# A gated network's two input products by Strassen's seven block products

**Profile.** How to read it: one execution, slowest core, us unless ns; L and a number is a source line. 1 busy time by engine, 2 the same in 40 slices (tenths; PEclk the granted TensorE clock), 3 DMA queues, 4 the chain that set the end, 5 groups by cost and what they waited for, 6 DMA issues and landing times.

```text
span 633.0 us, 10533 instructions
## 1 busy us (share of the span) xinstructions
PE 609.6 (96%) x3282; PEld 494.9 (78%) x3283; DVE 273.9 (43%) x657; ACT 264.3 (42%) x503; POOL 102.2 (16%) x203
## 2 busy tenths in 40 slices
PE   8899999988999999998999999999999999999995
PEld 6677666767888888886888888888888888888884
DVE  7688888784464455455437311121111121111110
ACT  4688887555564565565455111132111122111112
POOL 7244334510001000104005000004000002000002
PEclk9899999999999999999999999999999999999998
DMA  8899788567856765766704000003000001000001
GB/s 237 262 290 267 234 258 245 203 205 278 300 176 188 262 214 166 240 243 249 296 34 133 1 1 0 1 4 129 0 0 0 0 0 66 0 0 0 0 0 66
DMA packets 37434, 83.06 MB, mean 131 GB/s; under 512 B 3104, under 2 KB 14496, under 8 KB 37024
## 3 DMA queue, kind: packets, MB, share of 16 engines
q0 software_dynamic: 13552, 55.09, 25.0%
q1 hardware_dynamic: 23856, 27.65, 14.8%
HBM read 65.37 MB, written 17.36 MB: 131 GB/s over the span
## 4 chain that ended last, share of the span: by engine, by line
PE 77%; DVE 8%; ACT 4%; DMA 4%; issue 3%; POOL 1%; DVEq 0%; ACTq 0%; POOLq 0%; SPq 0%
PE wide L642 14%; PE wide L644 14%; PE wide L643 14%; PE bank L642 9%; PE bank L644 9%; PE bank L643 9%; DVE score L1149 3%; ACT prob L894 2%; PE wide L744 2%; DMA k_sb<-k_in 2%; DMA raw<-wab_in 2%; PE bank L703 1%; DVE wbuf L1234 1%; PE wide L681 1%; DMA slot_x<-x_sorted 1%
## 5 line engine op out<-in xcount | busy, mean ns | idle before, releaser
L644 PE MATMUL wide<-ffn_xT,wbuf 128*128 128x512 f32 x288 | 112.0, 389 | 0.0
L642 PE MATMUL wide<-ffn_xT,wbuf 128*128 128x512 f32 x288 | 112.0, 389 | 0.0
L643 PE MATMUL wide<-ffn_xT,wbuf 128*128 128x512 f32 x288 | 112.0, 389 | 0.0
L1343 DVE TENSOR_TENSOR prod<-wide,a_sb 128x512 f32<-128x512 f32 x36 | 24.9, 691 | 195.4 <-ACT a_sb L1008 195.4
L1008 ACT ACTIVATE a_sb<-wide 128x512 f32<-128x512 f32 x36 | 21.5, 597 | 187.4 <-PE wide L644 187.4
L1234 DVE TENSOR_TENSOR wbuf<-raw,wbuf 128x2048 f32 (+1 forms) x36 | 80.9, 2288 | 37.0 <-ACT wbuf L917 36.0
L917 ACT ACTIVATE wbuf<-raw 128x2048 f32 (+1 forms) x36 | 67.0, 1907 | 19.4 <-issue 7.1
L644 PEld LDWEIGHTS wide<-ffn_xT,wbuf 128*128 128x128 f32 x288 | 54.1, 188 | 11.2
L643 PEld LDWEIGHTS wide<-ffn_xT,wbuf 128*128 128x128 f32 x288 | 54.1, 188 | 11.2
L642 PEld LDWEIGHTS wide<-ffn_xT,wbuf 128*128 128x128 f32 x288 | 54.1, 188 | 11.2
L894 ACT ACTIVATE prob<-score,negmax 128x256 f32<-128x256 f32 x96 | 47.8, 501 | 21.5 <-DVE negmax L1149 21.5
(11 more groups left out here) (188 smaller groups left out, 1023.1 us busy)
## 6 DMA issues: line engine op xcount, KB each, us to landing
raw<-w_in POOLq DMA_DIRECT2D x12, 2048.0 KB, 9.7
raw<-w_in POOLq DMA_DIRECT2D x16, 512.0 KB, 5.9
raw<-wab_in POOLq DMA_DIRECT2D x3, 2048.0 KB, 10.3
k_sb<-k_in SPq DMA_DIRECT2D x12, 448.0 KB, 6.6
slot_x<-x_sorted SPq DMA_DIRECT2D x17, 257.0 KB, 2.7
y_sorted<-slot_y SPq DMA_DIRECT2D x16, 257.0 KB, 6.6
y_sorted<-zeros SPq DMA_DIRECT2D x12, 257.0 KB, 4.8
q_sb<-q_in SPq DMA_DIRECT2D x12, 256.0 KB, 5.0
```

The lines of the kernel that those rows point to most:

```text
L642: nc.tensor.matmul(out, left[0], right[0], start=first, stop=False)
L643: nc.tensor.matmul(out, left[0], right[1], start=False, stop=False)
L644: return nc.tensor.matmul(out, left[1], right[0], start=False, stop=last)
L1343: V.tensor_tensor(prod[:, f % 2, :], ab_ps[f % 2][1], a_sb[:], ALU.mult).then_inc(s_g, 1)
```

**Timings so far.**

| what | value |
| --- | --- |
| median of 3 runs | 633.49 us (632.84 to 635.42) |
| profiled execution, its own time | 634.83 us |
| its span in the profile | 633.0 us |
| TensorE matmul busy | 609.6 us (96%) |
| TensorE weight load busy | 494.9 us (78%) |
| VectorE busy | 273.9 us (43%) |
| ScalarE busy | 264.3 us (42%) |
| GpSimd busy | 102.2 us (16%) |
| VectorE busy from 390 to 470 us | 15.19 of 80 us |
| ScalarE busy from 390 to 470 us | 16.01 of 80 us |
| TensorE granted clock from 390 to 470 us | 1.00 |

**Task.**

```python
def _moe2_setup():
    n_tokens, d_model, d_ff = (1536, 512, 1536)
...
def _moe2_ref(x, w_a, w_b, w_out) -> np.ndarray:
    a = x @ w_a
    b = x @ w_b
    return (a * b @ w_out).astype(np.float32)
...
def reference(**kwargs):
...
    x = np.ascontiguousarray(attn_out.transpose(0, 2, 1, 3)).reshape(B * S, H * D)
    x = _moe_ref(x=x, **moe_kwargs)
    return _moe2_ref(x=x, **moe2_kwargs)
```

**Change tried.** The gated network now takes two groups of 768 tokens. In a group, the tokens split into two halves of 384, the contraction into two halves of 256, and a and b of one block of 128 hidden columns are the two column halves of the weight block. So [a b] of a block is a 2 by 2 block product, and it is made from seven products (Strassen's, in Winograd's form) of 256 x 384 tokens with 256 x 128 weights, each as three matmuls on high and low parts. VectorE makes four sums of the token parts once a group, four sums of the weight parts in every block, and puts the seven products together (u2, u3, c21, c22, c12) through one ScalarE copy and two PSUM banks. The weights of a block are now split into high and low parts in every block of either group, as seven operands, and no longer once ahead of the stage. The output has six accumulators in place of four, filled one block behind. Also in the change: other places in SBUF, and a smaller mixed piece (the last third of w_out with the first two blocks of w_a and w_b).

The core of the diff (TensorE, ScalarE's and VectorE's loops, VectorE's and ScalarE's helpers):

```diff
-CHUNK = 512
-NCHUNK = NTOK // CHUNK
-CT = CHUNK // P
+GROUPS = 2
+CT = T // GROUPS
+TOK = CT * P // 2
+BLOCKS = GROUPS * KF2
+PART7 = 2 * P
...
-        ab_ps = [(half[0], half[1]), (half[2], half[3])]
-        acc_ps = pb
+        acc_ps = [bank[:] for bank in pb] + half[0:2]
+        work_ps = half[2:4]
...
+            def part(b, i, bank, fresh, done):
+
+                pe.wait_ge(s_wlo, 7 * b + i + 1)
+                pe.wait_ge(s_xlo, 7 * (b // KF2) + i + 1)
+                for k in range(2):
+                    w = tuple(w_op[b % 2][:, i, m, k * P:(k + 1) * P] for m in range(2))
+                    x = tuple(x_op[i][:, m, k, :] for m in range(2))
+                    for left, right in ((0, 0), (0, 1), (1, 0)):
+                        last = nc.tensor.matmul(bank[:, 0:TOK], w[left], x[right], start=fresh and not (k or left or right),
+                                                stop=done and k == 1 and left == 1, skip_group_check=True)
+                last.then_inc(s_p, 1)
+
+            def accumulate(b, js):
+
+                f, g = b % KF2, b // KF2
+                m, o = (0, f * DM) if f < 8 else (1, (f - 8) * DM)
+                hi, lo = (wbuf[:, 0, m, x, o:o + DM] for x in range(2))
                 for j in js:
-                    g = tuple(prod_s[f % 3][:, x, j * P:(j + 1) * P] for x in range(2))
-                    product(acc_ps[j][:], g, (hi, lo), f == 0, f == KF2 - 1).then_inc(s_acc, 1)
-
-            with pe.Fori(0, NCHUNK) as c:
-                pe.wait_ge(s_fxl, CT * c + CT)
-                for f in range(KF2):
-                    ab(c, f)
-                    if 1 < f < KF2 - 1:
-                        accumulate(c, f - 2)
-                with pe.If(c < NCHUNK - 1):
-                    for j in range(CT):
-                        if j % 2 == 0:
-
-                            pe.wait_ge(s_g, KF2 * c + KF2 - 1 + j // 2)
-                        transpose_rows(c + 1, j, half[j])
-                accumulate(c, KF2 - 3)
-                for j in range(CT):
-                    for f in (KF2 - 2, KF2 - 1):
-                        accumulate(c, f, [j])
+                    pe.wait_ge(s_gl, 2 * b + 1 + j // 3)
+                    if f == 0 and g:
+                        pe.wait_ge(s_oc, j + 1)
+                    t = slice(j % 3 * P, j % 3 * P + P)
+                    left = tuple(prod_s[b % 2][j // 3][x][:, t] for x in range(2))
+                    product(acc_ps[j], left, (hi, lo), f == 0, f == KF2 - 1).then_inc(s_acc, 1)
+
+            for b in range(BLOCKS):
+                one, two = work_ps[b % 2], work_ps[1 - b % 2]
+                if b:
+                    pe.wait_ge(s_c21, b)
+                if b - 1 in ROWS_AT:
+                    pe.wait_ge(s_xr, CT + b - ROWS_AT[0])
+                part(b, 0, one, True, False)
+                if b:
+                    pe.wait_ge(s_c12, b)
+                part(b, 1, two, True, False)
+                pe.wait_ge(s_p1c, b + 1)
+                part(b, 2, one, False, True)
+                pe.wait_ge(s_u2, b + 1)
+                part(b, 3, two, False, False)
+                if b == 1:
+                    pe.wait_ge(s_yc, n)
+                if b:
+                    accumulate(b - 1, (0,))
+                pe.wait_ge(s_u3, b + 1)
+                part(b, 4, two, False, True)
+                if b:
+                    accumulate(b - 1, (1, 2, 3))
+                pe.wait_ge(s_g, 2 * b + 1)
+                part(b, 5, one, True, False)
+                if b in ROWS_AT:
+                    pe.wait_ge(s_c21, b + 1)
+                    transpose_rows(1, b - ROWS_AT[0], two)
+                if b:
+                    accumulate(b - 1, (4,))
+                if 0 < b < BLOCKS - 1:
+                    accumulate(b - 1, (5,))
+                pe.wait_ge(s_c22, b + 1)
+                part(b, 6, one, False, True)
+            accumulate(BLOCKS - 2, (5,))
+            accumulate(BLOCKS - 1, range(CT))
...
+            def token_high(g, i):
+
+                if i == 0:
+                    act.wait_ge(s_xr, CT * g + 3)
+                elif i in (2, 6):
+                    act.wait_ge(s_xr, CT * g + CT)
+                else:
+                    act.wait_ge(s_ts, 12 * g + 12)
+                if g:
+                    act.wait_ge(s_p, 7 * (KF2 - 1) + i + 1)
+                nc.scalar.activation(x_op[i][:, 0], x_source(i), ACT.Copy).then_inc(s_xhi, 1)
+
+            def weights_high(b):
+
+                if b > 1:
+                    act.wait_ge(s_p, 7 * (b - 1))
+                elif b:
+                    act.wait_ge(s_p, 1)
+                block_weights_loaded(act, b)
+                for i in range(7):
+                    if i in NEEDS_SUM:
+                        act.wait_ge(s_ws, 4 * b + NEEDS_SUM[i])
+                    nc.scalar.activation(w_op[b % 2][:, i, 0, :], w_source(b, i), ACT.Copy).then_inc(s_whi, 1)
+
+            def gated_high(b, h):
+                act.wait_ge(s_g, 2 * b + 1 + h)
+                if b > 1:
+                    act.wait_ge(s_acc, CT * (b - 1))
+                nc.scalar.activation(prod_s[b % 2][h][0][:], prod[h][:], ACT.Copy).then_inc(s_gh, 1)
+
+            def copy_out(g, j):
+                act.wait_ge(s_acc, CT * (KF2 * g + KF2 - 1) + j + 1)
+                if g:
+                    act.wait_ge(s_out[j], 16)
+                else:
+                    act.wait_ge(s_home, T)
+                nc.scalar.activation(out_sb[j][:], acc_ps[j], ACT.Copy).then_inc(s_oc, 1)
 
...
+            for b in range(BLOCKS):
+                last_of_group = b == KF2 - 1
+                if b:
+                    gated_high(b - 1, 1)
+                if b == ROWS_AT[0]:
+                    act.wait_ge(s_ys, 16 * n + 16)
+                if b == KF2 + 1:
+                    for j in (4, 5):
+                        copy_out(0, j)
+                act.wait_ge(s_p, 7 * b + 1)
+                if b:
+                    act.wait_ge(s_c21, b)
+                nc.scalar.activation(p1[:], work_ps[b % 2][:, 0:TOK], ACT.Copy).then_inc(s_p1c, 1)
+                if last_of_group:
+                    token_high(1, 0)
+                if b + 1 < BLOCKS:
+                    weights_high(b + 1)
+                if last_of_group:
+                    for i in range(1, 4):
+                        token_high(1, i)
+                gated_high(b, 0)
+                if b in ROWS_AT:
+                    copy_rows(1, b - ROWS_AT[0], work_ps[1 - b % 2])
+                if last_of_group:
+                    for i in range(4, 7):
+                        token_high(1, i)
+                if b == KF2:
+                    for j in range(4):
+                        copy_out(0, j)
+            gated_high(BLOCKS - 1, 1)
...
+            def token_sums(g, j):
+
+                dve.wait_ge(s_xr, CT * g + j + 4)
+                a, b = slice(j * P, (j + 1) * P), slice(TOK + j * P, TOK + (j + 1) * P)
+                n = 12 * g + 4 * j
+                V.tensor_tensor(t1[:, :, a], x_top[:, :, b], x_top[:, :, a], ALU.subtract).then_inc(s_ts, 1)
+                dve.wait_ge(s_ts, n + 1)
+                V.tensor_tensor(t2[:, :, a], x_low[:, :, b], t1[:, :, a], ALU.subtract).then_inc(s_ts, 1)
+                V.tensor_tensor(x_top[:, :, b], x_low[:, :, b], x_top[:, :, b], ALU.subtract).then_inc(s_ts, 1)
+                dve.wait_ge(s_ts, n + 2)
+                V.tensor_tensor(t4[:, :, a], x_low[:, :, a], t2[:, :, a], ALU.subtract).then_inc(s_ts, 1)
+
+            def token_low(g, i):
+
+                dve.wait_ge(s_xhi, 7 * g + i + 1)
+                V.tensor_tensor(x_op[i][:, 1], x_source(i), x_op[i][:, 0].bitcast(F32), ALU.subtract).then_inc(s_xlo, 1)
+
+            def weight_sums(b):
+
+                block_weights_loaded(dve, b)
+                w = block_weights(b)
+                V.tensor_tensor(ws[:, 0, :], w[:, 2, :], w[:, 3, :], ALU.add).then_inc(s_ws, 1)
+                dve.wait_ge(s_ws, 4 * b + 1)
+                V.tensor_tensor(ws[:, 1, :], ws[:, 0, :], w[:, 0, :], ALU.subtract).then_inc(s_ws, 1)
+                V.tensor_tensor(ws[:, 2, :], w[:, 0, :], w[:, 2, :], ALU.subtract).then_inc(s_ws, 1)
+                dve.wait_ge(s_ws, 4 * b + 2)
+                V.tensor_tensor(ws[:, 3, :], w[:, 1, :], ws[:, 1, :], ALU.subtract).then_inc(s_ws, 1)
+
+            def weights_low(b, parts):
+
+                for i in parts:
+                    dve.wait_ge(s_whi, 7 * b + i + 1)
+                    V.tensor_tensor(w_op[b % 2][:, i, 1, :], w_source(b, i), w_op[b % 2][:, i, 0, :].bitcast(F32),
+                                    ALU.subtract).then_inc(s_wlo, 1)
+
+            def gated_low(b, h):
+                dve.wait_ge(s_gh, 2 * b + 1 + h)
+                V.tensor_tensor(prod_s[b % 2][h][1][:], prod[h][:], prod_s[b % 2][h][0][:].bitcast(F32),
+                                ALU.subtract).then_inc(s_gl, 1)
 
...
+            for b in range(BLOCKS):
```

(230 more changed lines are left out.)

15 lines of the change are left out of this document (2 added, 13 removed).

**Estimate beforehand.** TensorE was taken to bound the gated network. The kernel before, 633.5 us, plus 7 for the stage and 11 for start, change of group and final stores gave 651 us, 8 times in 10 within 628 to 664.

**Outcome.** New time over old: 1.0785, so slower.

The kernel with the change takes 685.52 us (median of 4 runs, 684.15 to 687.07) against 634.45 us (632.84 to 637.85) for the kernel before in the same runs: a ratio of 1.0785, 95% interval 1.0743 to 1.0828. It is 51 us slower.

A forecast was written before the change was run, and what follows sets the result against it.

The forecast's parts named there:

- The chain: Between a block's seventh product and the next's fourth: 4.5 to 4.9 us against 3.1 of matmuls, TensorE waiting 1.4 to 1.8.
- The start: Preparing seven token operands (768 columns, 0.96 us each on VectorE) delays the gated network's start by about 4 us.
- Columns: Gated network: 1,008 matmuls of 384 columns replace 864 of 512; at 0.170 us each, 196 us becomes 171, 25 won.
- The block: Each of 24 gated-network blocks takes about 12.8 us, 11.2 of it matmuls; the stage 308 us, 7 over before.
- The change of group and the end: Token operands delay the change of group by about 4 us; six final stores in place of four cost about 3.

**Why the prediction was right in direction and wrong in size.**

The forecast was slower, 651 us with a range of 628 to 664; measured were 685.5 us. The direction and the main mechanism were right. The main cause of the slowdown is a serial chain from block to block: TensorE ends a block's seventh product, and the fourth product of the next block must wait for u2, which on VectorE stands behind c12, the gated product, its two halves and four weight sums. The chain takes 4.39 us in the trace, against three products of 1.06 us. With the same operations in an order that takes this chain away, a block falls from 13.27 to 11.74 us and the kernel from 685.5 to 650.8 us: 34.7 of the 51 us (32.3 us within the stage, by one trace of each). The granted clock was 1.00 in the blocks compared, so it had no part in their difference.

What failed was the size of two terms of the sum. The start was put at about 4 us and cost some 19, the larger miss; the matmuls of a block were put at 11.2 us and take 11.74. Point by point:

- **Columns: right.** The sum expected 0.170 us a matmul by columns, and 25 us won. Thirty matmuls in a row took 5.24 us, 0.175 each. The recorded weight load (192 ns) is longer than that, but it does not set the pace. The Trainium skill, in "TensorE: Matmul & The Clock Gate", section "LDWEIGHTS (loading the stationary operand)", puts a weight load at its columns over 1.2 GHz, which gives an estimate of 107 ns for 128 columns. The recorded 192 ns is longer; the pace shows only that loads did not hold up the matmuls, not how long one takes by itself.
- **The saving was real, and smaller than the wait.** At 11.74 us, without the wait, 24 blocks take 281.8 us; the whole stage before, from its first product to its last matmul, took 299.0 us. That is 17.3 us won, and 22 block boundaries at 1.53 us give 34 back.
- **The chain: right.** Forecast were 4.5 to 4.9 us and 1.4 to 1.8 us of wait a block; 4.39 and 1.53 were measured. VectorE's summed work was not the limit: with the weight sums alone moved behind u3 a block took 12.17 us, 1.1 less, and with the low half behind u2 and ScalarE's copy of the first product ahead of the high half 11.74, another 0.43.
- **The block: mis-sized by 0.5 us.** The sum put it at 12.8 us, 11.2 of matmuls and 1.6 of wait. A block was 13.27. The wait held; the matmuls take 11.74 in the order that leaves TensorE no idle time. Of the 0.5 us, 0.3 is pace (0.175 us in place of 0.170 at 384 columns, 0.232 in place of 0.227 at 512), and 0.2 is the fifth product, whose first weight load waits 0.39 us for u3 in either order: it takes 1.27 us, other products 1.06. Over 24 blocks that is some 11 us.
- **The start: the worst miss.** "The start by about 4 us" counted seven token operands on VectorE and nothing else. In the trace the first product came 7.2 us later than before (16.15 against 8.98 us from the last slot's transposes). One reason is that ScalarE did the first block's weights ahead of the row copies, and so the last down product of the experts waited too. And the first block took 19.4 us (337.91 to 357.33) for seven products that take 7.4 us at 1.06. Together some 19 us. Part of it is TensorE's granted clock: after 5 us in which TensorE was busy 0.26 us it was 0.57 on the mean of the next 5 us, and 0.50 in the first block, 1.2 of 2.4 GHz. That activity releases the clock and idleness lowers it is what the Trainium skill says in "TensorE: Matmul & The Clock Gate", "Part 1: The HAM clock gate"; the trace agrees, and with TensorE kept busy by matmuls that nobody reads it stayed at 1.00. With those 56 matmuls added the stage took 358.3 us in place of 361.7, 3.5 us less. With the waits of the blocks gone, the start filled and the rows copied first as well, the first product came 11.92 us after the last slot's transposes. The rest, token preparation on two engines, was not tried.
- **The change of group and the end: right.** The two blocks around the change took 14.81 and 16.50 us, 4.8 us over two others (forecast 4). From the last matmul to the end it is 10.2 us in place of 6.4, with six stores in place of four: 3.7 us (forecast 3).
- **Ahead of the stage.** The profiled execution reached the last slot's transposes 3.2 us later than that of the kernel before. The code up to there is the same but for the places of some buffers and what the last weight loads fetch. Among all the profiled executions that point lies between 317 and 322.6 us. In that of the change TensorE is idle 2.68 us for the first loads of k, in that of before 1.23; in the three with a filled start (317.0, 317.7 and 319.9 us) there is no such wait. That explains some 1.5 us of the 3.2 at most; the cause stays open.

The spans add up: 17.3 us won at 11.74 us a block; lost 33.7 in the waits between blocks, 7.2 ahead of the first product and 11.9 in the first block, 4.8 at the change of group, 2.7 in six row transposes inside blocks (0.45 each), 0.6 in the last block, 3.7 at the end, 3.2 ahead of the stage. That gives 50.5 us, by which the spans differ. The forecast had no term for the row transposes and for what lies ahead of the stage.

**What to carry to other kernels.**

When a change gives TensorE less to do and VectorE more, write down, for each engine, the queue order across the boundary of two iterations: here VectorE had time to spare in a block (in the order at 11.74 us a block TensorE is never idle and VectorE busy 58 of 80 us) and still cost 1.53 us a block, because work with slack stood ahead of the one sum that TensorE waited for. Put the operation that releases TensorE first, and work for the next iteration behind it. Count besides what happens once: the start, where other engines prepare operands, cost here some 19 us, more than the 17 that the new form won.

**What the runs showed of the hardware that was not expected.**

- A product of six matmuls whose first weight load waits for a sum on VectorE takes about 0.2 to 0.25 us more than one that follows other matmuls (1.27 to 1.31 against 1.06 us). This holds too where the matmuls before it leave no idle time on TensorE: for the fifth product the weight load alone waits, 0.39 us.
- A few microseconds of little work halve the granted clock for longer than the idle time itself. TensorE was idle 4.74 us and busy 0.26 us from 325 to 330 us. The granted clock was 0.75 in these 5 us and 0.57 in the next, with TensorE busy throughout; that is an estimated 7 us at 0.50. At the change of group it fell too, to 0.66 from 515 to 520 us, after 2.27 us busy in the 5 us before.
- Operations of VectorE that do not depend on the one just before run closer than their records say. Weight sums and low parts of 256 columns are recorded at 416 to 424 ns, but in a row they start 0.33 to 0.35 us apart; the second sum, which needs the first, started 0.46 us after it:

```profile
326.41 0.43 DVE L1402 TENSOR_TENSOR ws<-raw 128x256 f32<-128x256 f32 x1 [1.30 <-issue]
326.87 0.43 DVE L1404 TENSOR_TENSOR ws<-ws,raw 128x256 f32<-128x256 f32 x1
327.21 0.42 DVE L1405 TENSOR_TENSOR ws<-raw 128x256 f32<-128x256 f32 x1
327.55 0.42 DVE L1407 TENSOR_TENSOR ws<-raw,ws 128x256 f32<-128x256 f32 x1
```
